# One chunk of 512 tokens, then one of 1024 whose first and third layer use seven block products for eight

**Profiler page.** One profiled execution on the slowest core, in us unless ns is written; L12 is line 12 of the kernel. 1 busy time (PEld: TensorE's weight loads), 2 busy tenths in 40 slices (PEclk: granted clock), 3 DMA queues, 4 the chain that ended last, 5 costly groups with the idle time before them and its releaser, 6 DMA issues.

```text
span 638.2 us, 9009 instructions
## 1 busy us (share of the span) xinstructions
PE 633.4 (99%) x3345; PEld 523.8 (82%) x3345; DVE 377.2 (59%) x675; ACT 204.0 (32%) x507; POOL 185.2 (29%) x252
## 2 busy tenths in 40 slices
PE   9999999999999999999999999999999999999998
PEld 5799888888888888888888888888888888888886
DVE  8997786754777225657755577721466653477410
ACT  5854445242443004252633144300222210244100
POOL 6835153352211111432523421111211122211110
PEclk9999999999999999999999999999999999999999
DMA  9851622332233343222323323333432234233301
GB/s 319 288 182 41 237 77 84 90 120 100 99 100 101 131 129 121 102 87 67 96 75 100 101 97 100 119 112 99 133 99 83 75 107 132 66 101 97 100 1 66
DMA packets 30762, 70.70 MB, mean 111 GB/s; under 512 B 8192, under 2 KB 12416, under 8 KB 30720
## 3 DMA queue, kind: packets, MB, share of 16 engines
q1 hardware_dynamic: 29280, 67.52, 32.8%
q10 hardware_dynamic: 1440, 2.62, 1.1%
HBM read 66.98 MB, written 3.15 MB: 110 GB/s over the span
## 4 chain that ended last, share of the span: by engine, by line
PE 96%; DVE 2%; issue 1%; POOL 1%; ACT 0%; DVEq 0%; POOLq 0%
PE mlp L420 22%; PE mlp L421 22%; PE mlp L422 22%; PE scores L546 3%; PE scores L545 3%; PE scores L547 3%; PE attn_out L546 2%; PE turns L546 2%; PE turns L545 2%; PE attn_out L547 2%; PE attn_out L545 2%; PE turns L547 2%; PE turns L375 2%; PE scores L357 2%; PE mlp L393 1%; PE mlp L396 1%
## 5 line engine op out<-in xcount | busy, mean ns | idle before, releaser
L1177 POOL TENSOR_SCALAR w_hi<-w_raw 128x1024 fp32r<-128x1024 f32 x108 | 124.1, 1150 | 320.5 <-PE mlp L422 232.9
L420 PE MATMUL mlp<-x_hi,w_hi 128*128 128x512 f32 (+1 forms) x512 | 195.2, 381 | 0.0
L853 DVE TENSOR_TENSOR w_lo<-w_raw,w_hi 128x1024 fp32r<-128x1024 f32 x108 | 143.6, 1334 | 86.3 <-POOL w_hi L1177 86.3
L421 PE MATMUL mlp<-x_lo,w_hi 128*128 128x512 f32 (+1 forms) x512 | 192.7, 376 | 0.0
L422 PE MATMUL mlp<-x_hi,w_lo 128*128 128x512 f32 (+1 forms) x512 | 192.5, 376 | 0.0
L420 PEld LDWEIGHTS mlp<-x_hi,w_hi 128*128 128x128 f32 x512 | 96.3, 188 | 19.3 <-issue 1.5
L422 PEld LDWEIGHTS mlp<-x_hi,w_lo 128*128 128x128 f32 x512 | 96.3, 188 | 17.7
L421 PEld LDWEIGHTS mlp<-x_lo,w_hi 128*128 128x128 f32 x512 | 96.4, 188 | 16.8
L965 DVE SCALAR_TENSOR_TENSOR elem<-elem,s_col 128x512 f32<-128x512 f32 x48 | 43.4, 909 | 34.6 <-ACT elem L730 34.6
L1150 POOL TENSOR_SCALAR probs<-probs,row_inv 128x184 f32<-128x184 f32 x88 | 38.4, 453 | 83.8 <-DVE row_inv L894 83.8
L420 PE MATMUL mlp<-hid_hi,w_hi 128*128 128x512 f32 x144 | 57.3, 398 | 0.0
(11 more groups left out here) (143 smaller groups left out, 807.0 us busy)
## 6 DMA issues: line engine op xcount, KB each, us to landing
w_raw<-in_w_up SPq DMA_DIRECT2D x60, 512.0 KB, 3.5
w_raw<-in_w_down SPq DMA_DIRECT2D x24, 512.0 KB, 3.5
w_raw<-in_w_down SPq DMA_DIRECT2D x24, 384.0 KB, 2.9
qT<-in_q_t SPq DMA_DIRECT2D x11, 256.0 KB, 4.8
out<-elem ACTq DMA_DIRECT2D x10, 256.0 KB, 2.1
kT<-in_k_t SPq DMA_DIRECT2D x4, 464.0 KB, 4.7
kT<-in_k_t SPq DMA_DIRECT2D x4, 400.0 KB, 4.9
v_all<-in_v_win SPq DMA_DIRECT2D x6, 256.0 KB, 6.8
```

Source lines behind the costliest of these rows:

```text
L420: pe.matmul(acc, wh, hi, start=first, stop=False)
L421: pe.matmul(acc, wh, lo, start=False, stop=False)
L853: dve.tensor_tensor(w_lo[n % RING][:, :, :], w_raw[n % RING][:, :, :], w_hi[n % RING][:, :, :].bitcast(F32), ALU.subtract).then_inc(w_lo_r ...
L1177: pool.tensor_scalar(w_hi[n % RING][:, :, :], w_raw[n % RING][:, :, :], 1.0, 0.0, ALU.mult, ALU.add).then_inc(w_hi_ready, 1)
```

**Starting point.**

- time, median of 3 runs: 640.34 us (640.33 to 640.62)
- span of the profiled execution: 638.2 us
- TensorE (PE): 633.4 us, 99%, 3345 matmuls
- VectorE (DVE): 377.2 us, 59%
- ScalarE (ACT): 204.0 us, 32%
- GpSimd (POOL): 185.2 us, 29%
- TensorE's granted clock: 9 (90% or more) in all 40 slices of the page
- chain that ended last: PE 96%, DVE 2%, issue 1%, POOL 1%

**Reference program.**

```python
x = attention(q, k, v)                       # 1536 x 512
# first block: d_model 512, d_ff 1536
xn = x / np.sqrt(np.mean(x * x, -1, keepdims=True) + 1e-6) * rms_g
g, val = xn @ w_gate, xn @ w_val             # layer 1
x = (g / (1 + np.exp(-g)) * val) @ w_out     # layer 2
# second block: d_ff 2048
r = np.maximum(x @ w_in, 0.0)                # layer 3
out = (s * (r * r) + b) @ w_out2             # layer 4
```

**Modification.** Chunk 0 stays (512 tokens, four stages), but all eight later attention tiles are now woven into it, one every 12 to 14 steps, into stage 3 and the head of stage 4 too. The other 1024 tokens become one wide chunk. In its layers 1 and 3, two column blocks of weights by two halves of the 512 inputs form a 2x2 block product with the two token halves; it is made from seven products (Strassen's scheme in Winograd's form) rather than eight. For each pair VectorE makes four mixed weight blocks (`mix`), GpSimd rounds seven blocks of 2x128 rows (`a_high`, `b_high`), VectorE makes the low parts (`a_low`, `b_low`), and ScalarE and VectorE add the products that could not be accumulated in PSUM (`c11`, `c22`, `c21`). Layer 1 has 12 such pairs (gate and value), layer 3 has 8. Layers 2 and 4 keep their number of products; each weight slot is loaded and split once for 1024 tokens. Their input's high and low parts (`hidden_high`, `hidden_low`, `g_wide_high`, `g_wide_low`) are made in separate passes over 1024 columns. In the wide chunk ScalarE makes the high parts of layers 2 and 4's weights. The mixed token blocks are made during chunk 0's stage 4 for layer 1, and between layers 2 and 3 for layer 3. A wide chunk has 504, 288, 336 and 384 matmuls of 512 columns in its layers.

```diff
-    BASES = ((7, 23, 39, 55), (3, 19, 35, 51), ())
+    BASES = (7, 19, 33, 45, 57, 69, 81, 93)
...
@@ TensorE @@
-            for c in range(NC):
-                stage1(c)
-                stage2(c)
-                stage3(c)
-                stage4(c)
+            stage1()
+            stage2()
+            stage3()
+            stage4()
+            pairs_of_values()
+            down_rest()
+            pairs_of_squares()
+            outputs_wide()
...
+            def pair_product(q, m):
+                wh, wl, blk, x, bank, opens = {
+                    M1: (a_at(w_hi, q), a_at(w_lo, q), 0, X11, 0, True), M2: (a_at(w_hi, q), a_at(w_lo, q), 1, X12, 2, True),
+                    M7: (a_at(w_hi, q), a_at(w_lo, q), 2, X_S3, 1, True), M5: (a_at(w_hi, q), a_at(w_lo, q), 3, X_S1, 0, False),
+                    M6: (a_at(w_hi, q), a_at(w_lo, q), 4, X_S2, 0, False),
+                    M4: (w_hi_b[:, q % 3], w_lo_b[:, q % 3], 0, X22, 1, False),
+                    M3: (w_hi_b[:, q % 3], w_lo_b[:, q % 3], 1, X_S4, 0, False)}[m]
+                for kk in range(KH):
+                    at = blk * KH + kk
+                    last = product(banks_of(q)[bank][:, :], wh[:, at, :], wl[:, at, :],
+                                   parts[:, x, 0, kk, :], parts[:, x, 1, kk, :], opens and kk == 0, kk == KH - 1, not opens)
+                return last
...
+            def m1(q):
+                pe.wait_ge(a_lo_ready, q + 1)
...
+            def m2(q):
...
+                    after(pe, c11_done, q - 1)
...
+            def m3(q):
+                pe.wait_ge(b_lo_ready, q + 1)
+                pe.wait_ge(u4_copied, q + 1)
...
+            def m4(q):
+                pe.wait_ge(c22_done, q + 1)
...
+            def m5(q):
+                pe.wait_ge(u2_copied, q + 1)
...
+            def m6(q):
+                pe.wait_ge(m1_copied, q + 1)
...
+            def m7(q):
...
+                    after(pe, c21_done, q - 1)
...
+            def pair_cycle(q, carried):
+                m1(q)
+                m2(q)
+                if carried:
+                    m3(q - 1)
+                m6(q)
+                m7(q)
+                if carried:
+                    m4(q - 1)
+                m5(q)
...
@@ VectorE @@
+            def mix(q):
...
+                dve.tensor_tensor(raw[:, 5:7, :, :].rearrange("p b k n -> p b (k n)"),
+                                  raw[:, 1:4:2, :, :].rearrange("p b k n -> p b (k n)"),
+                                  raw[:, 2, :, :].rearrange("p k n -> p (k n)").unsqueeze(1).to_broadcast([P, 2, KH * P]),
+                                  ALU.subtract).then_inc(mixed1, 1)
+                dve.wait_ge(mixed1, q + 1)
+                dve.tensor_tensor(raw[:, 7, :, :], raw[:, 3, :, :], raw[:, 5, :, :], ALU.add).then_inc(mixed2, 1)
+                dve.wait_ge(mixed2, q + 1)
+                dve.tensor_tensor(raw[:, 0, :, :], raw[:, 4, :, :], raw[:, 7, :, :], ALU.subtract).then_inc(mixed3, 1)
...
+            for q in range(PAIRS1):
+                if q > 0:
+                    c22(q - 1)
+                if q > 1:
+                    p2(q - 2)
+                c11(q)
+                if q > 1:
+                    h2(q - 2)
+                if q + 1 < PAIRS1:
+                    a_low(q + 1)
+                if q > 0:
+                    h1(q - 1)
+                p1(q)
+                if q + 1 < PAIRS1:
+                    b_low(q + 1)
+                if q + 2 < PAIRS1:
+                    mix(q + 2)
+                if q == PAIRS1 - 2:
+                    hidden_low(0)
+                    hidden_low(1)
+                if q == PAIRS1 - 1:
+                    narrow_low(0)
+                    hidden_low(2)
+                    hidden_low(3)
+                if q > 0:
+                    c21(q - 1)
...
@@ GpSimd @@
+            for q in range(PAIRS):
+                a_high(q)
+                b_high(q)
```

More of the change, by code:

```diff
@@ L94, in attention_moe_program @@
[L94 to L102, removed]
@@ new lines, in attention_moe_program @@
+        neg_max = [sb_early(f"neg_max{i}", [P, H]) for i in range(2)]
+        row_sum = [sb_early(f"row_sum{i}", [P, H]) for i in range(2)]
+        row_inv = [sb_early(f"row_inv{i}", [P, H]) for i in range(2)]
+        squares, sq_sum = sb_early("squares", [P, NPAIR, P]), sb_early("sq_sum", [P, P])
+        mean_eps, rstd, warm = sb_early("mean_eps", [P, 1]), sb_early("rstd", [P, 2]), sb_early("warm", [P, 1])
+        early.close()
+        parts = sb("parts", [P, 7, 2, KH, HT], F32R)
+        w_hi_b, w_lo_b = sb("w_hi_b", [P, 3, 4, P], F32R), sb("w_lo_b", [P, 3, 4, P], F32R)
@@ L106, in attention_moe_program @@
+        first, second, fourth = sb("first", [P, 2, HT]), sb("second", [P, 2, HT]), sb("fourth", [P, 2, HT])
         M = [ctx.enter_context(nc.psum_tensor(f"mlp{i}", [P, 512], F32)) for i in range(4)]
@@ new lines, in gw_hi, with q_count, halves @@
+        def gw_hi(kt):
+            return x_rows_r[:, kt % KEPT, :]
+        def q_count(q, which):
+            order = [(p, w) for p in range(2) for w in (11,)] + [(0, 22), (0, 21)]
+            for p in range(2, PAIRS - PAIRS1):
+                order += [(p - 1, 22), (p, 11), (p - 1, 21)]
+            order += [(PAIRS - PAIRS1 - 1, 22), (PAIRS - PAIRS1 - 1, 21)]
+            return order.index((q - PAIRS1, which)) + 1
+        def halves(t):
+            return slice(t * HT, (t + 1) * HT)
@@ L230, in attention_moe_program, with staged @@
+        def staged(t):
+            return elem[t - 6][:, :] if t > 5 else (first, second, fourth)[t // 2][:, t % 2, :]
         block = ctx.enter_context(nc.Block())
@@ new lines, in pairs_of_values, with down_rest @@
+            def pairs_of_values():
+                for q in range(PAIRS1):
+                    pair_cycle(q, q > 0)
+                last = PAIRS1 - 1
+                down_wide(0, 0, 0, False)
+                m3(last)
+                down_wide(0, 1, 0, False)
+                down_wide(0, 2, 0, False)
+                m4(last)
+                down_wide(0, 3, 0, False)
+            def down_rest():
+                pe.wait_ge(h1_ready, PAIRS1 - 1)
+                for kt in range(KEPT):
+                    down_wide(0, kt, 1, kt == KEPT - 1)
+                for k in (1, 2):
+                    for kt in range(KEPT * k, KEPT * (k + 1)):
+                        down_wide(k, kt, 0, False)
+                        down_wide(k, kt, 1, k == 1 and kt == 2 * KEPT - 1)
+                pe.wait_ge(h2_ready, PAIRS1)
+                for k in (0, 1):
+                    for kt in range(KEPT * k, KEPT * (k + 1)):
+                        down_wide(3 + k, kt, 2, False)
+                        down_wide(3 + k, kt, 3, kt % KEPT == KEPT - 1)
+                for o in (2, 3):
+                    for kt in range(2 * KEPT, F1):
+                        down_wide(5, kt, o, False)
@@ new lines, in pairs_of_squares @@
+            def pairs_of_squares():
+                a, b = PAIRS1, PAIRS1 + 1
+                m1(a)
+                m7(a)
+                m1(b)
+                m7(b)
+                m2(a)
+                m6(a)
+                m2(b)
+                m5(a)
+                m6(b)
+                m3(a)
+                m5(b)
+                m4(a)
+                for q in range(PAIRS1 + 2, PAIRS):
+                    pair_cycle(q, True)
+                last = PAIRS - 1
+                for t in (0, 1):
+                    out_wide_tile(0, t)
+                m3(last)
+                for t in (0, 1):
+                    out_wide_tile(1, t)
+                for t in (0, 1):
+                    out_wide_tile(2, t)
+                m4(last)
+                for t in (0, 1):
+                    out_wide_tile(3, t)
@@ L843, in _ @@
-            for t in range(TILES):
-                act.wait_ge(stored[t], 16 * NC)
+            for n, piece in enumerate(PIECES):
+                for r in range(4):
+                    attention_steps(4 * n + r)
+                    if r == 1 and n > 0:
+                        h_high(PIECES[n - 1])
+                    if r == 2:
+                        tanh_gate(piece)
+            h_high(PIECES[-1])
+            for s in range(QUARTERS, WIDE_AT):
+                attention_steps(s)
+                if s % 6 == 0 and s > QUARTERS:
+                    x2_high((s - QUARTERS) // 6 - 1)
@@ new lines, in _ @@
+            x_part_high(X_S1, first[:, :, :], 1)
+            x_part_high(X_S2, second[:, :, :], 2)
+            x_part_high(X_S3, fourth[:, :, :], 3)
+            x_part_high(X_S4, fourth[:, :, :], 4)
+            for t in range(TILES):
+                if t % 2 == 1:
+                    copy_out(t)
+                    store(t - 1)
+                    store(t)
+            for q in range(PAIRS1):
+                if q > 0:
+                    copy_u4(q - 1)
+                if q > 1:
+                    tanh2(q - 2)
+                copy_m1(q)
+                tanh1(q)
+                copy_u2(q)
```

(227 more changed lines are left out.)

952 lines of the change are left out of this document (662 added, 290 removed).

**Forecast.** The prediction took TensorE to bound the kernel: 640.3 us less 27.2 us for 120 removed matmuls gives a floor of 613.1 us, plus 6 us given back where VectorE can't keep up makes 619 us, range 613.5 to 629 us.

**Outcome.** Run time went up by 1.8%.

The kernel became slower: 652.1 us (650.31 to 652.85, 4 runs) for 640.38 us (640.33 to 640.62), a ratio of 1.0176 with a 95% interval of 1.0162 to 1.0191. The profiled execution has a span of 648.4 us, where that of before had 638.2 us.

What follows compares the result with a forecast made beforehand.

Steps and rivals of the forecast that it cites:

- TensorE bounds the kernel, and 120 matmuls at 0.227 us are 27.2 us: Wide chunk's layers 1 and 3: 120 fewer matmuls than two chunks had, worth 27.2 us, as TensorE is the bound.
- The floor of 613 us: Whole kernel: 640.3 us less 27.2 us for the removed matmuls, 613.1 us before anything is given back.
- A matmul of 512 columns keeps its 0.227 us: All 512-column matmuls: 0.227 us each, from eighteen starts in 4.08 us before the change; time goes as their number.
- The pairs are where VectorE gives time back: Wide chunk's pairs: VectorE needs 9.0 us (layer 1) or 8.8 (layer 3) per TensorE's 9.5; some cycles lose a few tenths.
- the turns between layers: Last two pairs of layers 1 and 3: 1024-column passes add some 7 us on VectorE, stalling TensorE 2 to 3 us first.
- I gave back 6 us in all: Whole kernel: the sum of time lost where VectorE can't keep up, 6 us on top of 613.1 us.
- Attention in stage 3 costs 2 us, since VectorE's work there comes near TensorE's: Chunk 0's stage 3: VectorE has 37 us for 43.5 us of matmuls, attention tiles add 5 to 6 each; 2 us allowed.
- The strongest way to end slower: All 20 pairs: VectorE's steps cost 1.5 us more per pair and set the pace (30 us), 645 us with stalls; slower: 0.04.

**Why the prediction was wrong.**

I predicted 619 us and the kernel took 652.1 us, outside the range and on the other side of 640.4 us. Main cause: chunk 0 now carries all eight later attention tiles, and the links of their chains (mask, exp, inverse, normalising) stand in ScalarE's, VectorE's and GpSimd's programs behind instructions that wait for TensorE or that come in a burst once it has finished a unit; TensorE then waits for the chain, 17.8 us in the trace, and a low clock in and behind such waits costs some 6 us more. That the place of the links decides is shown by moving them; the standing behind an instruction that waits for TensorE was followed back for the longest wait alone. The second cause, shown by moving tensors alone, is a slower pace of 1352 matmuls, some 8.5 us. Putting the chain's links earlier in these programs, with the attention steps ahead of the stage's own and the last mean of squares three steps later, and placing the operands alike, took the same work from 652.1 to 625.9 us.

- *TensorE bounds the kernel, and 120 matmuls at 0.227 us are 27.2 us.* The count was right. The floor of 613 us was not reached, but with four edits of order and place the kernel came to 625.9 us, 14.6 us below the kernel before, and of the 12.8 us above the floor some 10 us are waits and low clock that the trace shows.
- *A matmul of 512 columns keeps its 0.227 us.* It didn't: 1352 of them came 229 to 235 ns apart on the mean of each kind, most of them 233 to 234. This term stood at nothing in the sum and measured some 8.5 us. The change puts `x_hi`, `x_lo` and `parts` 32 bytes off a multiple of 64 and 96 bytes off the place of the weights' tensors, modulo 512. With 416 unused bytes ahead of them the products took 226.7 ns and the kernel 646.7 us, 5.4 us less, although it waited and stood at half clock for longer. The order of the allocations stands in the two kernels; I didn't look at it.
- *The pairs are where VectorE gives time back.* This was mis-sized, and the wrong place to look. By the profile after, VectorE's twelve instructions for a pair of layer 1 are 8.6 us (I had 9.0) for 9.5 us of TensorE, or 9.8 us at the slower pace, and TensorE waits nowhere within the pairs but at the last one of layer 3. Of the turns between layers, 2 to 3 us at the first and less at the second, only the second shows: 1.6 us. I gave back 6 us in all, 4 of them here; the wide chunk lost 9 us, 6.8 of it pace.
- *Attention in stage 3 costs 2 us, since VectorE's work there comes near TensorE's.* This is the step that failed: the 2 us measured 17.8 us of waits and some 6 us of low clock, all but 1.8 us of the waits in chunk 0's stages 3 and 4. I added up VectorE's busy time and compared it with TensorE's. In stage 3 VectorE was busy for 43.5 of 76.7 us, 57%, while TensorE lost its time; over the stage no engine was short of capacity, though at single waits VectorE had a queue to work off, 4 us without a gap ahead of one of 2.0 us. With the links one or two steps earlier, along with the other edits, the same work took 66.2 us. What counted is which instruction stands ahead of which. A tile's transposes stand 5 and 7 steps (7 and 10 us) behind its scores; mask, exp, inverse and normalising go through three engines in that time, and in stage 3 a link on ScalarE or VectorE can start only when TensorE is done with the unit whose relu or square stands ahead of it. In the kernel before, no tile was woven into stage 3, so nothing of this could be seen in its waits.
- *The strongest way to end slower* was named as 1.5 us more per pair, 645 us. The kernel did end slower, but not by that: pairs were on time.

The Trainium skill says on its page "PSUM — Partial Sum Buffer", section "Engine vs sequencer instructions", that the queues of ScalarE, VectorE and GpSimd are strict FIFO. The trace agrees: ScalarE sat idle for 5.43 us ahead of a relu, with an exp behind it whose masked scores were there.

The same skill says on its page "SBUF — State Buffer", section "Operand start alignment", that an operand must start at a multiple of its element size, and that this is about legality, not speed. All placements here were legal, and the two placements compared differ by 5.8 ns per matmul (232.5 and 226.7).

**What to carry to other kernels.**

When work is woven into a stage that had none, don't size it by busy time: take one chain that crosses engines, write down for each link what stands ahead of it in its engine's program and what that waits for, and compare the sum with the distance to the matmul that needs the result. When a diff moves or reorders allocations, compare the start addresses of every matmul's two operands (modulo 512 bytes in this kernel), before trusting the old pace. A wait of a few microseconds on TensorE can cost more than itself, as the clock may fall with it (here some 6 us on 17.8 us of waits); and a delayed consumer only helps if all consumers of the chain are delayed.

**What the runs showed of the hardware.**

- Matmuls of 512 columns in this float32 format came 226.7 ns apart where the tensors of weights and moving operand both began at byte 128 modulo 512, and 232 to 234 ns apart on the mean where they began 32, 96 or 128 bytes apart; where both began at byte 224 it was 231.9 ns, at byte 256 229.7 ns. In the kernel before, 32 unused bytes cost 14 us. Why is not shown.
- TensorE was granted half its clock, matmuls 0.43 us apart, behind waits of 3.3 and 1.2 us within 6 us, behind one of 2.0 us, and within one of 3.6 us. The length of one wait does not tell it: after waits of 2.0 and 1.8 us at 227 and 234 us and one of 1.6 us at 556 us in the same trace the clock stayed full, and in the kernel of 625.9 us it fell behind one of 1.8 us.
- Four normalisings on GpSimd took 1.60 us in all while VectorE was idle, and 2.55 us while VectorE squared and subtracted beside them for part of that time. The Trainium skill says on its page "GPSIMD Engine Reference", section "8. Key points", that GpSimd shares its SBUF interfaces with VectorE and contends with VectorE's instructions that have two SBUF inputs, which these had; the two rows agree, by 0.95 us, though no run here changes this alone. GpSimd, for the time of 1.60 us (start, duration, instruction):

```profile
168.87 1.60 POOL L2007 TENSOR_SCALAR probs<-probs,row_inv 128x184 f32<-128x184 f32 x4 [12.49 <-DVE row_inv L1472]
```
